# Splitting the first expert's weights inside the attention stage instead of behind it

## What was changed

The load of expert 0 leaves SP. ScalarE issues it, in four DMAs of 1 MB, at the end of step 5. The loop of steps 6 to 29 becomes two loops on VectorE and GpSimd: steps 6 to 13 as before, and steps 14 to 29 with one piece of 512 columns each. At the end of each of these sixteen steps VectorE casts the piece's high part, and GpSimd, behind its own work of the step, subtracts to get the low part. VectorE waits for the whole load once, ahead of the second loop. The eight ScalarE and the eight GpSimd operations behind attention are gone; GpSimd adds 8 to `w_split` ahead of routing. TensorE and ScalarE keep their single loop.

```diff
+EARLY = 512
+EARLY_FROM, EARLY_TO = 3, 7
...
+        def early_cols(g_, u):
+            n = (g_ - EARLY_FROM) * 4 + u - 2
+            return [WX[:, 0, x, bass.ds(n * EARLY, EARLY)] for x in range(2)] + [raw[0][:, bass.ds(n * EARLY, EARLY)]], n
+
+        def attention_in_parts(engine, one_step, extra, ready=None, x_rows=None):
+            for t in range(6):
+                one_step(t // 4, t % 4)
+            for g0, g1, also in ((1, EARLY_FROM, False), (EARLY_FROM, EARLY_TO, True)):
+                if also and ready is not None:
+                    ready()
+                with engine.Fori(g0, g1) as g_:
+                    for g, u in ((g_, 2), (g_, 3), (g_ + 1, 0), (g_ + 1, 1)):
+                        one_step(g, u)
+                        if also:
+                            extra(g, u)
+            for t in range(HEADS - 2, HEADS + 5):
...
-            load_expert(0, 0, parts[0:1])
             load_v(PAIRS - 2, 0)
-            load_expert(0, 0, parts[1:2])
             load_v(PAIRS - 1, 1)
...
-            attention(pool, one_step)
+            def early_low(g_, u):
+                (high, low, source), n = early_cols(g_, u)
+                pool.wait_ge(w_high, n + 1)
+                pool.wait_ge(*((k1_done, 4 * g_ + u + 1) if u % 2 else (q2_done, 4 * g_ + u + 2)))
+                nc.gpsimd.tensor_tensor(low, source, high.bitcast(F32), ALU.subtract).then_inc(w_early, 1)
+                pool.wait_ge(w_early, n + 1)
+
+            attention_in_parts(pool, one_step, early_low)
+            pool.wait_ge(w_early, 16)
+            pool.sem_inc(w_split, W_CHUNKS)
...
-            for n in range(W_CHUNKS):
-                pool.wait_ge(w_high, n + 1)
-                cols = slice(W_CHUNK * n, W_CHUNK * (n + 1))
-                nc.gpsimd.tensor_tensor(WX[:, 0, 1, cols], raw[0][:, cols], WX[:, 0, 0, cols].bitcast(F32),
-                                        ALU.subtract).then_inc(w_split, 1)
-
-
-            pool.wait_ge(w_split, W_CHUNKS)
...
                 copy_out()
+                if isinstance(g_, int) and (g_, u) == (1, 1):
+                    load_first_expert()
+
+            def load_first_expert():
+                for dram, c0, chunks, width, loaded in ((w1, 0, DC, F, w1_loaded), (w2, W1C, FC, DM, w2_loaded)):
+                    for z in range(2):
+                        part = slice(chunks // 2 * z, chunks // 2 * (z + 1))
+                        act.dma_start(raw[0][:, c0 + width * part.start:c0 + width * part.stop]
...
-                        nc.scalar.activation(WX[:, 0, 0, cols], raw[0][:, cols], ACT.Copy).then_inc(w_high, 1)
...
-            attention(dve, one_step, x_rows)
+            def early_high(g_, u):
+                (high, low, source), n = early_cols(g_, u)
+                nc.vector.tensor_copy(high, source).then_inc(w_high, 1)
+
+            def early_ready():
+                dve.wait_ge(w1_loaded[0], 32)
+                dve.wait_ge(w2_loaded[0], 32)
+
+            attention_in_parts(dve, one_step, early_high, early_ready, x_rows)
```

More of the change, by code:

```diff
@@ L383, in program @@
         w_high = sem("w_high")
+        w_early = sem("w_early")
         w_split = sem("w_split")
@@ L451, in attention @@
                 one_step(g_ + 1, 1)
+            for t in range(HEADS - 2, HEADS + 5):
+                one_step(t // 4, t % 4)
+                if x_rows is not None and t >= HEADS + 5 - B:
+                    x_rows(t - (HEADS + 5 - B))
+        def early_cols(g_, u):
[3 more added lines that the diff above has]
+            for t in range(6):
+                one_step(t // 4, t % 4)
+            for g0, g1, also in ((1, EARLY_FROM, False), (EARLY_FROM, EARLY_TO, True)):
[6 more added lines that the diff above has]
+                            extra(g, u)
             for t in range(HEADS - 2, HEADS + 5):
@@ L822, in one_step @@
                 copy_out()
+                if isinstance(g_, int) and (g_, u) == (1, 1):
[5 more added lines that the diff above has]
+                        act.dma_start(raw[0][:, c0 + width * part.start:c0 + width * part.stop]
+                                      .rearrange("p (c f) -> p c f", f=width),
+                                      dram[0].rearrange("(c p) f -> p c f", p=P)[:, part, :]).then_inc(loaded[0], 16)
             def x_rows(b):
@@ L1157, in _ @@
                     nc.vector.tensor_copy(high, source).then_inc(w_high, 1)
-                    dve.wait_ge(w_high, W_CHUNKS * e + n + 1)
+                    dve.wait_ge(w_high, 16 + W_CHUNKS * (e - 1) + n + 1)
                     nc.vector.tensor_tensor(low, source, high.bitcast(F32), ALU.subtract).then_inc(w_split, 1)
```

## What the kernel has to compute

```python
scores = scale * np.matmul(q, k.transpose(0, 1, 3, 2))             # then causal mask and a bias from cumsum(s)
attn = np.exp(scores - max); attn = attn / (sum + 1e-09)
x = (attn @ v), as [B * S, H * D]                                  # 2304 x 512
noisy_logits = x @ w_gate + np.log1p(np.exp(x @ w_noise)) * noise
top2 = np.argpartition(-noisy_logits, 2, axis=1)[:, :2]            # two experts a token, weights by softmax
for e in range(E):                                                 # E = 8, F = 1024
    h = np.maximum(x[mask] @ w1[e], 0.0)
    out[mask] += top2_w[mask, k, None] * (h @ w2[e])
gate = 1.0 / (1.0 + np.exp(-(x @ w_gate))); val = x @ w_val
return (gate * val @ w_out)
```

## Where the time went without the edit

| | before |
|---|---|
| median of three runs | 1315.4 us |
| the profiled execution's own time | 1316.61 us |
| its span, first to last instruction | 1314.8 us |
| TensorE busy | 1251.3 us, 95% |
| VectorE, ScalarE, GpSimd busy | 521.8, 494.9 and 372.8 us |
| mean granted TensorE clock | 0.978 |

### Its profile

The page is one execution under the profiler, slowest core; times in us unless marked ns, Lnnn a source line. Parts: engine busy times, 40 slices in busy tenths (PEclk is TensorE's granted clock), DMA queues, the critical chain, the costliest instruction groups (busy, mean ns, idle before and its releaser), DMA issues.

```text
span 1314.8 us, 23335 instructions
## 1 busy us (share of the span) xinstructions
PE 1251.3 (95%) x7406; PEld 1084.3 (82%) x7407; DVE 521.8 (40%) x896; ACT 494.9 (38%) x1052; POOL 372.8 (28%) x405
## 2 busy tenths in 40 slices
PE   6999999926999999999999999999999999999998
PEld 5777777826888888888888888789999999999997
DVE  6788777696006060523324143333122222312211
ACT  5788887312343343343343333421212121121211
POOL 3222221263335354545445455401010010100000
PEclk7999999967999999999999999999999999999999
DMA  4232324351124366242415141211010020100000
GB/s 101 54 76 58 79 55 156 134 195 27 34 78 144 100 203 228 82 141 76 160 48 175 41 135 48 89 32 49 25 49 25 1 63 10 48 24 0 24 1 24
DMA packets 100344, 101.50 MB, mean 77 GB/s; under 512 B 70128, under 2 KB 70128, under 8 KB 100272
## 3 DMA queue, kind: packets, MB, share of 16 engines
q1 hardware_dynamic: 84144, 64.12, 16.4%
q0 software_dynamic: 7344, 20.87, 5.7%
q10 hardware_dynamic: 8816, 15.99, 3.3%
HBM read 80.06 MB, written 22.73 MB: 78 GB/s over the span
## 4 chain that ended last, share of the span: by engine, by line
PE 88%; DVE 6%; issue 3%; ACT 2%; DMA 1%; ACTq 0%; DVEq 0%; POOL 0%; POOLq 0%
PE PB L1412 10%; PE PB L1411 10%; PE PB L1410 10%; PE PD L1410 9%; PE PD L1412 9%; PE PD L1411 8%; PE PA L1412 4%; PE PA L1410 4%; PE PA L1411 4%; PE PD L1353 3%; PE PB L1334 3%; PE PC L1445 3%; PE PC L1304 2%; PE PB L1336 2%; PE PA L1418 1%
## 5 line engine op out<-in xcount | busy, mean ns | idle before, releaser
L1157 DVE CAST WX<-raw 128x1024 fp32r<-128x1024 f32 x56 | 56.0, 999 | 284.5 <-DMA raw<-in_moe_w 284.5
L1200 DVE TENSOR_TENSOR gv<-sig,PB 128x384 f32<-128x384 f32 x72 | 39.9, 554 | 298.8 <-PE PB L1412 298.7
L713 POOL TENSOR_TENSOR hsTl<-hsT,hsTh 128x512 fp32r<-128x512 f32 x84 | 123.5, 1491 | 108.5 <-ACT hsT L876 108.4
L1410 PE MATMUL PB<-WX,xsTh 128*128 x344 | 138.2, 402 | 1.5 <-POOL xsTl L704 1.5
L1412 PE MATMUL PB<-WX,xsTl 128*128 x344 | 135.3, 393 | 0.0
L1410 PE MATMUL PD<-WX,hsTh 128*128 x336 | 135.2, 402 | 0.0
L1411 PE MATMUL PB<-WX,xsTh 128*128 x344 | 135.0, 393 | 0.0
L1412 PE MATMUL PD<-WX,hsTl 128*128 x336 | 131.6, 392 | 0.0
L1411 PE MATMUL PD<-WX,hsTh 128*128 x336 | 130.9, 390 | 0.0
L777 ACT ACTIVATE prob<-scores,nmax 128x128 f32<-128x128 f32 (+4 forms) x160 | 96.0, 600 | 39.3 <-DVE nmax L998 37.3
L914 ACT ACTIVATE sig<-PA 128x384 f32<-128x384 f32 x72 | 35.4, 492 | 186.3 <-PE PA L1412 186.3
(11 more groups left out here) (249 smaller groups left out, 2738.5 us busy)
## 6 DMA issues: line engine op xcount, KB each, us to landing
raw<-in_moe_w SPq DMA_DIRECT2D x32, 1024.0 KB, 5.2
y_d<-ys ACTq DMA_DIRECT2D x43, 256.0 KB, 2.9
out<-fin SPq DMA_DIRECT2D x18, 256.0 KB, 2.1
qin<-in_q SPq DMA_DIRECT2D x32, 128.0 KB, 2.4
kin<-in_k SPq DMA_DIRECT2D x32, 128.0 KB, 2.4
vin<-in_v SPq DMA_DIRECT2D x32, 128.0 KB, 2.3
x_d<-xtok ACTq DMA_DIRECT2D x16, 256.0 KB, 2.0
raw_g<-in_moe_w_gate SPq DMA_DIRECT2D x4, 768.0 KB, 4.7
```

The source lines that it names most:

```text
L713: nc.gpsimd.tensor_tensor(hsTl[:, cols], hsT[:, cols], hsTh[:, cols].bitcast(F32), ALU.subtract).then_inc(hTl_done, 1)
L1157: nc.vector.tensor_copy(high, source).then_inc(w_high, 1)
L1200: nc.vector.tensor_tensor(gv[:, :], sig[:, :], PB[:, 512 * (f % 2):512 * (f % 2) + GN], ALU.mult).then_inc(gv_done, 1)
L1410: pe.matmul(acc, hi, w_hi, start=first, stop=False)
```

## A guess before measuring

Attention was taken as bound by TensorE alternating with VectorE and ScalarE, routing by VectorE waiting for GpSimd. Routing -8.2, attention +5.4 and load +1.4 gave -1.4 us from 1315.4: 1314.0 us, range 1307.5 to 1319.0.

## Measured

Run time stayed within half a per cent, down by 0.34%.

The changed kernel takes 1311.45 us (median of six runs, 1309.57 to 1313.61), the kernel before 1315.89 us (six runs, 1313.95 to 1317.65). The ratio is 0.9966, with a 95% interval of 0.9956 to 0.9976: 0.34% faster, 4.4 us, where 1.4 us had been forecast, within a range of 1307.5 to 1319.0 us. The profiled executions differ by less: 1313.16 against 1316.61 us of their own time, 1311.5 against 1314.8 us of span.

What follows compares the result with a forecast made beforehand.

Steps and rivals of the forecast that it cites:

- the rival in which TensorE hides the casts: Attention: loop is TensorE's alone, VectorE's slack takes up the casts; 1308.6 us, chance 0.22.
- both terms of cost: Sixteen casts at attention's step ends, 5.4 us, and ScalarE's issue of the load between steps 5 and 6, 1.4 us.
- Routing: Up to L1392: VectorE's operations no longer wait for GpSimd's eight subtractions; 8.2 us off.
- Its parts: Path to L1392: `Ln` 0.8 us earlier, L1063 to L1067 5.65 us less, first L1075 1.66 us less.
- the rival that routing is slow by something else: Routing: something other than GpSimd slows its operations, so the 8.2 us stay; 1322.2 us, chance 0.05.
- Attention: Steps 14 to 29: sixteen VectorE casts at the step ends make attention 5.4 us longer.
- Both places: VectorE's step ends: even to odd, a cast costs 0.41 us; odd to even, 0.26 us.
- A cast here costs all of its 0.41 us: Even-to-odd step boundary: `copy(4)` and `least(0)` touch, so each of eight casts costs 0.41 us, 3.3 us in all.
- the second term: Odd-to-even step boundary: VectorE has 0.15 us in hand, so each of eight casts costs 0.26 us, 2.1 us in all.
- The load: Between steps 5 and 6: ScalarE's 2.26 us of issue less 0.82 idle make `exp(0)` 1.44 us late; 1.4 us once.
- The rival in which ScalarE stands until older loads have landed: Step 5: third and fourth DMA each wait for an older one, ScalarE stands 10.4 us longer; 1324.4 us, chance 0.08.
- Collision: Attention: casts meet GpSimd's copies, or those run late, sixteen casts paying up to 0.66 us more; 1324.6 us, chance 0.07.

Runs made afterwards that it cites:

- the kernel that changes nothing else: Kernel before, with GpSimd's eight subtractions behind attention left out, ScalarE's casts and SP's loads kept in place: 1307.09 us, ratio 0.9935.
- memsets: Kernel before, with each of GpSimd's eight subtractions replaced by a memset of the same 128x1024 tile: 1308.7 us.
- subtractions only: Changed kernel without VectorE's sixteen casts, GpSimd's sixteen subtractions kept (of a tile from itself): 1309.35 us.
- load on SP: Changed kernel with expert 0's load issued by SP ahead of its loop, not by ScalarE in step 5: 1312.07 us, ratio 0.9973.
- odd ends: Changed kernel with eight pieces of 1024 columns, each at the end of an odd step, instead of sixteen of 512: 1313.07 us.
- the casts only: Changed kernel without GpSimd's sixteen subtractions, VectorE's sixteen casts kept: 1310.97 us.
- the cast ahead of `least(2)`: Changed kernel with VectorE's cast moved from the step's end to behind `least(1)`: 1307.89 us, ratio 0.9929.

## Review

### Why the prediction was right, and where its sum was off

The time alone could not have shown the forecast right: 1311.45 us lies nearly midway between the forecast's 1314.0 and the 1308.6 of the rival in which TensorE hides the casts, and the range took in both. The sum was off by 2 us against the traces, since both terms of cost were too large, and by another 1 us by the chance of the clock (below). What speaks for the forecast is each place by itself.

**Routing** (-8.2) was right in size and mechanism: 8.19 us in the change and the same in the kernel that changes nothing else. Its parts held too: `Ln` 0.84 us earlier for the 0.8 taken, L1063 to L1067 at 0.32 to 0.33 us. The rival that routing is slow by something else is out.

**Attention** (+5.4) had the right mechanism and a term too large; measured, 3.98 us. Both places pay, as forecast, and the rival that TensorE hides the casts is out (13.76, not 13.27). What failed is the step "A cast here costs all of its 0.41 us". The 0.41 was the right duration, but a neighbour starts 0.08 us before the end of the one ahead of it, so a cast moves what follows by 0.33. The same took the second term from 0.26 to 0.33 - 0.15 = 0.18. With these the sum is 8 x (0.33 + 0.18) = 4.1. The earlier trace rows had it in view: `copy(4)` is busy 0.49 us, and `least(0)` starts 0.41 behind it.

Here the prediction set a figure of a page aside for the wrong reason. The row of the Trainium skill (VectorE: DVE Perf Modes, the section on the TRN2 errata) gives 0.33 us for 512 columns and 0.59 for 1024, and it was dropped since the trace has 0.69 for 1024. The same section says that this row is too low for the duration of one operation, whose measured fixed term is about 150 cycles instead of 58; by that the estimate for the duration is 0.42 and 0.69 us. The traces agree with both, each for its own quantity: the casts are busy for 0.42 and 0.68 to 0.69 us, and what stands behind them starts 0.33 and 0.60 us after them. The page does not say that its row is that distance; these rows do. The 4.1 us that it gave for the sum stand against 3.98 measured.

**The load** (+1.4) measured 0.8. What failed is that ScalarE was taken as held for the whole 2.26 us less its 0.82 of idle time. The issue began while ScalarE still computed `exp(4)`, which hides 0.87 us of it; between the end of the issue (45.23) and `exp(0)` (45.60) 0.37 us come on top, which the prediction did not have. So `exp(0)` was 0.95 late instead of 1.44, and 0.79 of it reached step 8. The rival in which ScalarE stands until older loads have landed is out: all four were issued in 2.23 us.

**Collision** did not occur: no cast of the sixteen is above 0.42 us (median 418 ns), and with the subtractions left out two steps are as long as with them.

The three together give -8.19 + 3.98 + 0.79 = -3.4, where the span moved by -3.3 and the profiled execution's own time by -3.45. The medians moved by 4.4. The profiled execution of the changed kernel is one of the two of its six that ran at the lower mean clock (0.980; 1313.16 and 1313.61 us), while the other four ran at 0.983 or 0.984 (1309.57 to 1311.52 us); the last section tells where this clock is lost.

### What to carry to other kernels

An added operation costs, on its engine, its distance from start to start and not its busy time, where the engine has nothing in hand; read the distance off two neighbours that touch in the timeline. Busy shares did not tell where it would be free (VectorE had 8 of 40 us idle, and a cast at the step's end still cost 0.33 or 0.18 us), the place did: ahead of a wait that is long enough it is free, and the time in hand is all the idle time up to the next result that another engine waits for. Work that is moved off a busy stretch can be worth more by what it no longer holds up there (8.2 us for eight subtractions that nobody waited for) than by its own duration.

### What the runs showed of the hardware

**Who is held by GpSimd.** Two-input operations of VectorE on 128x160 tiles take 0.33 us beside GpSimd's memsets and 1.98 to 2.35 us beside its subtractions; the one-input operation is held by both (1.46 and 1.90 us). The Trainium skill (SBUF — State Buffer, the section on who interferes with whom) tells of an exclusive lock between the two engines on a shared pair of ports. It states this very difference: a VectorE instruction with two SBUF inputs contends with a GpSimd instruction that reads SBUF, not with one that only writes it, while a `tensor_scalar` from SBUF to SBUF can take the pair in a mode that uses both ports and then contends with either. The two traces agree, the one with memsets in a single execution: L1063 to L1067 have two SBUF inputs, L1061 is such a `tensor_scalar`.

**The clock at the start of the experts.** From the token lists (L1138, L1172) to the end of the span the thirteen profiled executions fall in two groups with nearly the same code behind: 1013.4 to 1014.3 us (before, the change, subtractions only, load on SP, memsets, odd ends) and 1011.1 to 1012.2 us (the other seven). In the first, TensorE's granted clock stays longer at 0.50 (1.2 GHz) in the stretch where TensorE waits for the first blocks. In five of the six it falls once more behind 315 us; with the pieces at odd ends it does not fall again, but rises later from the fall before. The views by stretch (PE, PEld, DVE, ACT, POOL busy, then the clock), first of the change, then of the kernel with the casts only, whose token lists are ready at the same 297.7, then of the one with odd ends:

```profile
308.00:312.00 4.00, 4.00 (x25) 3.79 (x24) 3.97 (x4) 0.00 (x0) 3.08 (x3) 0.81 0.35 15
...
316.00:320.00 4.00, 1.86 (x14) 1.29 (x12) 0.00 (x0) 3.42 (x6) 1.39 (x2) 0.97 0.00 0
320.00:324.00 4.00, 3.98 (x11) 3.22 (x12) 0.00 (x0) 2.13 (x4) 3.25 (x3) 0.60 0.22 66
```

```profile
308.00:312.00 4.00, 4.00 (x25) 3.56 (x25) 3.96 (x4) 0.00 (x0) 3.19 (x3) 0.96 0.34 15
...
316.00:320.00 4.00, 1.85 (x12) 1.43 (x12) 0.00 (x0) 3.78 (x8) 1.39 (x2) 1.00 0.00 0
320.00:324.00 4.00, 4.00 (x19) 3.30 (x18) 0.00 (x0) 1.48 (x2) 3.52 (x3) 1.00 0.20 66
```

```profile
308.00:312.00 4.00, 4.00 (x20) 3.87 (x20) 3.93 (x5) 0.00 (x0) 3.19 (x3) 0.61 0.34 13
...
320.00:324.00 4.00, 3.54 (x16) 2.94 (x17) 0.00 (x0) 2.58 (x5) 2.84 (x5) 1.00 0.17 44
```

The change and the kernel with casts only had been idle for half of the stretch from 316 to 320 us; one lost the clock behind it and one did not. It is worth some 2 us. No single edit decides it, since one and the same kernel falls on either side. The mean granted clock that is recorded with every run shows this: it is 0.983 to 0.985 in the seven profiled executions, 0.980 in five of the six, and 0.978 in that of the kernel before; and the six runs of the changed kernel have 0.980 in two and 0.983 or 0.984 in four. What decides it stays open, and so does whether a kernel leans to one side: the load on SP has 0.979 to 0.981 in eight of ten runs, the cast ahead of `least(2)` 0.982 to 0.985 in all five. Differences of 2 us between single executions are therefore not put down to an edit here. The start of step 6 varied as well, from 42.6 to 44.4 us, between kernels with nearly the same code up to there.
